# Hand-over from the expert tiles to the last layer: weight splits moved and halved, first groups by token tile, stores by 128 rows

### Which function is being tuned?

```python
def reference(**kwargs):
    attn_out = _attn_ref(**attn_kwargs)          # pooled queries, softmax attention, (2, 8, 576, 64)
    B, H, S, D = attn_out.shape
    x = np.ascontiguousarray(attn_out.transpose(0, 2, 1, 3)).reshape(B * S, H * D)   # (1152, 512)
    x = _moe_ref(x=x, **moe_kwargs)              # top 2 of 8 experts, F = 1024
    return _moe2_ref(x=x, **moe2_kwargs)

def _moe2_ref(x, w_in, w_out):                   # w_in (512, 2048), w_out (2048, 512)
    h = x @ w_in
    g = h * np.cos(h)
    return (g @ w_out).astype(np.float32)
```

### What was edited?

The first two pieces of w_out are split during the last expert tile, and the other two as four halves in groups 2 to 5 of the first block. Each token row's two gathers count on semaphores of their own, so that scaling waits for the first only. TensorE runs 38 matmuls on old data, whose result is not used, behind the last expert tile. Hidden groups 0 and 1 of the first block are computed by token tile (128 columns) instead of by block (384). At a block's first output group each bank waits for its own copy. The output is stored in nine parts of 128 rows instead of three of 384.

```diff
@@ -51,6 +51,8 @@
 NBLK = TT // BLK_T
 GRING = 4
 RING = 10
+HALF = 1024
+WARM_Y = 38
 NDIRECT = 3
 GATHERS = [(NDIRECT, 8), (8, 13), (13, SLOTS_T)]
 ROUND = 1.5 * 2.0 ** 23
@@ -193,6 +195,9 @@
         gather_in0 = sem("gather_in0")
         gather_in1 = sem("gather_in1")
         gather_in2 = sem("gather_in2")
+        second_in0 = sem("second_in0")
+        second_in1 = sem("second_in1")
+        second_in2 = sem("second_in2")
         xa_done = sem("xa_done")
         x2_done = sem("x2_done")
         ft_done = sem("ft_done")
@@ -216,6 +221,7 @@
         stage_in = (stage_in0, stage_in1)
         rows_in, slots_out = (rows_in0, rows_in1, rows_in2, rows_in3), (slots_out0, slots_out1)
         gather_in = (gather_in0, gather_in1, gather_in2)
+        second_in = (second_in0, second_in1, second_in2)
         first_in = (first_in0, first_in1, first_in2)
 
         ps = ctx.enter_context(nc.psum_tensor("ps", [P, 8, BANK], F32))
@@ -463,14 +469,15 @@
                 if j < 2:
                     sp.wait_ge(w_ready, WPIECES * (E + 1) + j - 1)
                 else:
-                    sp.wait_ge(gather_in2, 32)
+                    sp.wait_ge(second_in2, 16)
                     sp.wait_ge(ol_done, j - 1)
                 sp.dma_start(stage[:, j % 2, :].rearrange("p (c f) -> p c f", f=DM), part).then_inc(stage_in[j % 2], 16)
             for blk in range(NBLK):
-                sp.wait_ge(out_ev, BLK_T * (blk + 1))
-                sp.dma_start(out[blk * BLK:(blk + 1) * BLK, :].rearrange("(m p) n -> p m n", p=P), osb[:, :, :]
-                             ).then_inc(out_stored, 16)
-            sp.wait_ge(out_stored, 16 * NBLK)
+                for m in range(BLK_T):
+                    i = BLK_T * blk + m
+                    sp.wait_ge(out_ev, i + 1)
+                    sp.dma_start(out[i * P:(i + 1) * P, :], osb[:, m, :]).then_inc(out_stored, 16)
+            sp.wait_ge(out_stored, 16 * BLK_T * NBLK)
 
 
         @block.gpsimd
@@ -617,7 +624,7 @@
                     pl.indirect_dma_start(
                         out=yg[:, i % BLK_T, n, :], out_offset=None, in_=y_slots[:, :],
                         in_offset=bass.IndirectOffsetOnAxis(ap=pos2_u[:, i, n:n + 1], axis=0)
-                    ).then_inc(gather_in[i % BLK_T], 16)
+                    ).then_inc((gather_in, second_in)[n][i % BLK_T], 16)
 
 
         @block.scalar
@@ -746,10 +753,26 @@
                 act.wait_ge(y_ev, t + 1)
                 act.dma_start(y_slots[bass.ds(t * P, P), :], ys[:, :]).then_inc(y_stored, 16)
 
+            def high_out(j):
+
+                act.wait_ge(stage_in[j % 2], 16 * (2 * (E + 1) + j // 2 + 1))
+                sc.copy(W[:, 1, 0, j * WPIECE:(j + 1) * WPIECE], stage[:, j % 2, :]).then_inc(oh_done, 1)
+
+            def high_half(k):
+
+                j, part = divmod(k, 2)
+                act.wait_ge(stage_in[j], 16 * (2 * (E + 1) + 2))
+                at = 2 * WPIECE + k * HALF
+                sc.copy(W[:, 1, 0, at:at + HALF], stage[:, j, part * HALF:(part + 1) * HALF]).then_inc(oh_done, 1)
+
             def tile_steps(t, first=False, left=3, more=None, stored=0):
                 move_h(t)
                 if not first:
                     store_y(t - 1)
+                if left == 0:
+                    for j in range(2):
+                        high_out(j)
+                    sc.activation(sine[:, :], halfpi[:, :], ACT.Sin)
                 if left >= 1:
                     relu_a(t + 1)
                 if left >= 2:
@@ -771,7 +794,7 @@
 
             def scale_first(i):
 
-                act.wait_ge(gather_in[i % BLK_T], 32 * (i // BLK_T + 1))
+                act.wait_ge(gather_in[i % BLK_T], 16 * (i // BLK_T + 1))
                 first = yg[:, i % BLK_T, 0, :]
                 sc.activation(first, first, ACT.Copy, scale=rt2[:, i, 2:3]).then_inc(xa_done, 1)
 
@@ -806,16 +829,9 @@
                 for m in range(BLK_T):
                     act.wait_ge(bank_out, BLK_T * blk + m + 1)
                     if m == 0:
-                        at_least(act, out_stored, 16 * blk)
+                        at_least(act, out_stored, 16 * BLK_T * blk)
                     sc.copy(osb[:, m, :], ps[:, m, :]).then_inc(out_ev, 1)
 
-            def high_out(j):
-
-                act.wait_ge(stage_in[j % 2], 16 * (2 * (E + 1) + j // 2 + 1))
-                sc.copy(W[:, 1, 0, j * WPIECE:(j + 1) * WPIECE], stage[:, j % 2, :]).then_inc(oh_done, 1)
-
-            high_out(0)
-            sc.activation(sine[:, :], halfpi[:, :], ACT.Sin)
             for step in TILE_STEPS:
                 for i, part in step:
                     (scale_first, high_f)[part](i)
@@ -827,8 +843,8 @@
                 if g > 0:
                     high_g(g - 1, (f - 1) % F2C)
                 cos_of(g)
-                if blk == 0 and f in (1, 4, 7):
-                    high_out(1 + f // 3)
+                if blk == 0 and 2 <= f < 6:
+                    high_half(f - 2)
                 if blk + 1 < NBLK and 8 <= f < 8 + len(TILE_STEPS):
                     for i, part in TILE_STEPS[f - 8]:
                         (scale_first, high_f)[part](BLK_T * (blk + 1) + i)
@@ -1041,6 +1057,20 @@
             ve.tensor_copy(tok_u[:, :], ps[:, 3, 0:STW]).then_inc(tokens_done, 1)
 
 
+            def low_out(j):
+
+                dve.wait_ge(oh_done, j + 1)
+                ve.tensor_tensor(W[:, 1, 1, j * WPIECE:(j + 1) * WPIECE], stage[:, j % 2, :],
+                                 W[:, 1, 0, j * WPIECE:(j + 1) * WPIECE].bitcast(F32), ALU.subtract).then_inc(ol_done, 1)
+
+            def low_half(k):
+
+                j, part = divmod(k, 2)
+                dve.wait_ge(oh_done, 2 + k + 1)
+                at = 2 * WPIECE + k * HALF
+                ve.tensor_tensor(W[:, 1, 1, at:at + HALF], stage[:, j, part * HALF:(part + 1) * HALF],
+                                 W[:, 1, 0, at:at + HALF].bitcast(F32), ALU.subtract).then_inc(ol_done, 1)
+
             def low_x(t):
                 dve.wait_ge(xh_ev, t + 1)
                 ve.tensor_tensor(xl[:, :, :].rearrange("p c n -> p (c n)"), ps[:, 4, :],
@@ -1069,7 +1099,11 @@
                     relu_d(t + 1)
                 if left >= 2:
                     low_x(t + 2)
+                if left == 0:
+                    low_out(0)
                 move_y(t)
+                if left == 0:
+                    low_out(1)
 
             low_x(0)
             relu_d(0)
@@ -1086,7 +1120,7 @@
 
             def add_second(i):
                 dve.wait_ge(xa_done, i + 1)
-                dve.wait_ge(gather_in[i % BLK_T], 32 * (i // BLK_T + 1))
+                dve.wait_ge(second_in[i % BLK_T], 16 * (i // BLK_T + 1))
                 first = yg[:, i % BLK_T, 0, :]
                 ve.scalar_tensor_tensor(first, yg[:, i % BLK_T, 1, :], rt2[:, i, 3:4], first, ALU.mult, ALU.add
                                         ).then_inc(x2_done, 1)
@@ -1103,13 +1137,6 @@
                 ve.tensor_tensor(gl[:, f % GRING, :], gg[:, f % 2, :], gh[:, f % GRING, :].bitcast(F32), ALU.subtract
                                  ).then_inc(gl_done, 1)
 
-            def low_out(j):
-
-                dve.wait_ge(oh_done, j + 1)
-                ve.tensor_tensor(W[:, 1, 1, j * WPIECE:(j + 1) * WPIECE], stage[:, j % 2, :],
-                                 W[:, 1, 0, j * WPIECE:(j + 1) * WPIECE].bitcast(F32), ALU.subtract).then_inc(ol_done, 1)
-
-            low_out(0)
             for step in TILE_STEPS:
                 for i, part in step:
                     (add_second, low_f)[part](i)
@@ -1132,8 +1159,8 @@
                 at_least(dve, gh_done, g - 1)
                 at_least(dve, gl_done, g - 1)
                 ve.tensor_tensor(gg[:, f % 2, :], hp, cs[:, :], ALU.mult).then_inc(g_done, 1)
-                if blk == 0 and f in (1, 4, 7):
-                    low_out(1 + f // 3)
+                if blk == 0 and 2 <= f < 6:
+                    low_half(f - 2)
                 if blk + 1 < NBLK and 8 <= f < 8 + len(TILE_STEPS):
                     for i, part in TILE_STEPS[f - 8]:
                         (add_second, low_f)[part](BLK_T * (blk + 1) + i)
@@ -1382,11 +1409,21 @@
                     last = pe.transpose(ps[:, 6 + i % 2, c * P:(c + 1) * P], yg[:, i % BLK_T, 0, c * P:(c + 1) * P], ident[:, :])
                 last.then_inc(ft_done, 1)
 
+            def first_hidden(g, m):
+
+                cols = slice(m * P, (m + 1) * P)
+                dst = ps[:, 3 + g, cols]
+                for c in range(DC):
+                    w = [W[:, 0, part, c * F2 + g * P:c * F2 + (g + 1) * P] for part in range(2)]
+                    pe.matmul(dst, w[0], fh0[:, c, cols], start=(c == 0), stop=False)
+                    pe.matmul(dst, w[0], fl0[:, c, cols], start=False, stop=False)
+                    last = pe.matmul(dst, w[1], fh0[:, c, cols], start=False, stop=(c == DC - 1))
+                if m == BLK_T - 1:
+                    last.then_inc(h2_done, 1)
+
             def last_hidden(g, f):
 
```

(26 more changed lines are left out.)

### What did one profiled run look like?

The page is one execution under the profiler, slowest core; times in us unless marked ns, Lnnn a source line. Parts: engine busy times, 40 slices in busy tenths (PEclk is TensorE's granted clock), DMA queues, the critical chain, the costliest instruction groups (busy, mean ns, idle before and its releaser), DMA issues.

```text
span 903.4 us, 15065 instructions
## 1 busy us (share of the span) xinstructions
PE 833.0 (92%) x4712; PEld 735.5 (81%) x4713; DVE 483.8 (54%) x949; ACT 411.1 (46%) x748; POOL 485.7 (54%) x251
## 2 busy tenths in 40 slices
PE   5999999999999927999998999999937999999997
PEld 2799999999999825888886888888826888999896
DVE  4778877887788671222221222222224675676564
ACT  1677777777777621211121122111124665465544
POOL 6456545654565928879999999889231020000000
PEclk9999999999999957999999999999977999999999
DMA  4211121112140337696544545463333020000000
GB/s 107 79 41 41 52 66 39 39 45 72 39 160 1 122 118 235 231 315 218 162 162 164 176 150 173 141 186 129 116 92 132 33 64 6 36 1 1 36 1 35
DMA packets 51359, 90.73 MB, mean 100 GB/s; under 512 B 9280, under 2 KB 18496, under 8 KB 50816
## 3 DMA queue, kind: packets, MB, share of 16 engines
q1 hardware_dynamic: 40512, 65.55, 22.1%
q10 hardware_dynamic: 7376, 13.50, 4.3%
q0 software_dynamic: 3440, 11.27, 4.2%
HBM read 73.26 MB, written 17.06 MB: 100 GB/s over the span
## 4 chain that ended last, share of the span: by engine, by line
PE 85%; DVE 6%; ACT 3%; POOL 2%; issue 2%; DMA 1%; SPq 0%; POOLq 0%; DVEq 0%; ACTq 0%
PE ps L1307 10%; PE ps L1309 10%; PE ps L1308 10%; PE ps L1187 6%; PE ps L1217 4%; PE ps L1235 4%; PE ps L1233 4%; PE ps L1234 4%; PE ps L1218 4%; PE ps L1394 3%; PE ps L1409 3%; PE ps L1396 3%; PE ps L1395 3%; PE ps L1410 3%; PE ps L1411 3%; PE ps L1178 3%
## 5 line engine op out<-in xcount | busy, mean ns | idle before, releaser
L548 POOL TENSOR_TENSOR W<-stage,W 128x2048 fp32r<-128x2048 f32 x36 | 165.5, 4599 | 2.7
L882 DVE TENSOR_REDUCE mx<-ps 128x1 f32<-128x384 f32 x240 | 127.1, 550 | 25.4 <-PE ps L1187 25.4
L545 POOL TENSOR_TENSOR W<-stage,zcol 128x2048 fp32r<-128x2048 f32 x34 | 122.5, 3602 | 10.2 <-PE ps L1309 10.2
L894 DVE TENSOR_TENSOR pl__76<-ps,ph 128x576 fp32r<-128x576 f32 x144 | 107.9, 749 | 35.5 <-ACT ps L687 35.5
L682 ACT ACTIVATE ph<-ps 128x576 fp32r<-128x576 f32 x144 | 93.9, 652 | 50.9 <-PE ps L1218 50.0
L687 ACT ACTIVATE ps<-ps 128x576 f32<-128x576 f32 x144 | 93.4, 649 | 0.0
L1307 PE MATMUL ps<-W,xh 128*128 x200 | 82.1, 410 | 5.7 <-POOL W L548 3.7
L1187 PE MATMUL ps<-kt,qat 128*128 128x384 f32 x240 | 84.7, 372 | 2.4 <-DVE mx L882 1.4
L742 ACT CAST hh<-ps 128x512 fp32r<-128x512 f32 x50 | 26.9, 590 | 131.4 <-PE ps L1346 131.4
L1233 PE MATMUL ps<-ph,vs 128*65 128x288 f32 x288 | 86.0, 299 | 0.4 <-ACT ot L654 0.4
L1235 PE MATMUL ps<-ph,vs 128*65 128x288 f32 x288 | 84.9, 295 | 0.0
(11 more groups left out here) (177 smaller groups left out, 1950.7 us busy)
## 6 DMA issues: line engine op xcount, KB each, us to landing
stage<-in_moe_w_dram SPq DMA_DIRECT2D x32, 1024.0 KB, 5.1
y_slots<-ys ACTq DMA_DIRECT2D x25, 256.0 KB, 2.0
x_slots<-ring SPq DMA_DIRECT2D x22, 256.0 KB, 3.3
xs<-x_slots ACTq DMA_DIRECT2D x22, 256.0 KB, 3.0
kn<-in_k_dram SPq DMA_DIRECT2D x16, 288.0 KB, 3.3
vn<-in_v_dram SPq DMA_DIRECT2D x16, 288.0 KB, 2.8
qn<-in_q_dram SPq DMA_DIRECT2D x16, 256.0 KB, 3.3
stage<-in_moe_w_in_dram SPq DMA_DIRECT2D x4, 1024.0 KB, 5.1
```

The source lines that it names most:

```text
L545: pl.tensor_tensor(W[:, slot, 0, part], stage[:, j % 2, :], zcol[:, :].to_broadcast([P, WPIECE]), ALU.add).then_inc(wh_done, 1)
L548: pl.tensor_tensor(W[:, slot, 1, part], stage[:, j % 2, :], W[:, slot, 0, part].bitcast(F32), ALU.subtract).then_inc(w_ready, 1)
L882: ve.tensor_reduce(mx3[:, i:i + 1], ps[:, bank_of(hh, ("m", i)), 0:PIECE], AX_X, ALU.max).then_inc(m_ev, 1)
```

### How fast was the old version?

| | |
|---|---|
| time, median of 3 runs | 906.69 us (905.51 to 907.85) |
| the profiled execution's own time | 905.42 us |
| its span in the trace | 903.4 us |
| busy: TensorE matmul (PE), weight load (PEld) | 833.0 us (92%), 735.5 us (81%) |
| busy: VectorE (DVE), ScalarE (ACT), GpSimd (POOL) | 483.8, 411.1, 485.7 us |
| mean granted TensorE clock | 0.97 |
| chain that ended last, by engine | PE 85%, DVE 6%, ACT 3%, POOL 2%, issue 2%, DMA 1% |

### What did the forecast say?

TensorE was taken to wait for the hand-over, then each group's ScalarE and VectorE chain, and later to be nearly full. Hand-over and splits 4.9, boundaries 1.2 and end 1.6 sum to 7.7 from 906.7: 899.0 us, range 895.0 to 904.0.

### What happened to the run time?

Change in run time: -0.5%.

The changed kernel takes 901.08 us (median; 899.89 to 903.44) against 905.76 us of the kernel before on the same chips: a ratio of 0.995 (95% interval 0.9933 to 0.9967), faster by 4.7 us, half a per cent.

What follows compares the result with a forecast made beforehand.

Steps and rivals of the forecast that it cites:

- hand-over, up to the first rounding: Between last expert tile and last layer: first rounding starts at 686.0 instead of 686.71 us, 0.7 us won.
- weight splits, behind the first rounding: First block's groups: four with half pieces take 4.7 us each, eighth output group starts at 722.4 instead of 727.32; 4.2 won.
- banks waited for one by one: At the two block boundaries, where TensorE idles 0.8 us around one: waiting per bank gives back 1.2 us for both together.
- stores of 128 rows: At the end: last store shrinks from 768 to 256 KB, landing in 2.0 instead of 3.6 us, 1.6 us won.
- I take 686.0, a gain of 0.7.: Start of the first rounding, in the hand-over: about 685 us if warm, 686.0 with part of the stretch cold.
- a share for a cold part: Before the first rounding: part of the stretch may be cold, so 686.0 us is taken instead of about 685.
- the scaling: In the hand-over: scaling of token rows waits for its own gather only, 0.7 us less.
- the way to the other side: Hand-over: clock dropped by 675, 48 narrow matmuls at 0.28 us, first group complete near 693.4, time 907 us; slower 0.05.
- that gap: TensorE in the hand-over: old-data matmuls end near 672 us and little follows until 678, so part may be cold.

### Why was the prediction right, and where it was wrong?

The forecast was 899.0 us, a gain of 7.7 us, with a range of 895 to 904. Measured were 901.08 us, a gain of 4.7 us. The traces are cut at the last copy of an expert tile's result y and at the first rounding, ScalarE's first step on the first hidden group of the last layer. The first row below is what the whole change did ahead of the first rounding. Each other row is what the stretch behind it lost when that part alone was put back:

| term | forecast | measured |
|---|---|---|
| hand-over, up to the first rounding | 0.7 won | 2.8 lost |
| weight splits, behind the first rounding | 4.2 won | 3.7 won |
| banks waited for one by one | 1.2 won | 1.9 won |
| stores of 128 rows | 1.6 won | 1.5 won |
| sum | 7.7 won | 4.3 won |

(The traces differ by 4.2 from the copy of y on; the spans by 3.9, since that copy came 0.3 us later after the change.) The forecast was right in direction and range, and within 0.7 us in every row but the first.

**The main cause of the gain** is the splitting of w_out, taken out of the chain of waits. With it put back alone, the kernel took 908.11 us instead of 901.08: 3.7 us of it behind the first rounding, 1.9 us ahead of it, and 1.4 us ahead of the copy of y, where the traces differ from each other anyway. **What kept the gain at 4.7 us** is the new order of the first two hidden groups, which met the half clock and cost about 5 us. The forecast had the 3.7 us, from the length of a whole piece (1.90 + 2.29 us, against 1.04 + 1.23 of a half one) in a chain that otherwise repeats each 3.35 us; it took 4.7 us for a group with a half piece, which measured 4.86, and four times that difference covers the step from its 4.2 to 3.7. With two whole pieces in place of the four halves, 1.3 of the 3.7 us are lost again: most of it comes from one piece less in the chain, the rest from halving.

**The step that failed is the hand-over: "I take 686.0, a gain of 0.7."** The first rounding came at 689.82 us, 26.41 us after the last copy of y, where it had been 23.58. Two things were mis-sized, against each other: the order of the groups in its clock lost 5.2 us, all the rest of the hand-over won 2.4 (with the order put back alone, the first rounding came 21.17 us behind the copy of y, for 23.58 before the change). That the two partly cancel was luck; the sum of the forecast had neither.

- The clock. The forecast counted 48 narrow matmuls (128 columns) ahead of the first rounding at 0.11 us each, warm, with a share for a cold part. They ran 0.21 us apart throughout, with the granted clock at 0.50 (1.2 GHz) from 675 to 695 us. With extra matmuls on old data between the turns of tokens, and all useful work the same, the clock stayed at 1.0, the same 48 ran 0.11 us apart, and the kernel took 895.88 us, 5.2 less. With the first two groups computed by block (twelve wide matmuls ahead of the first rounding), at the half clock, it took 896.2, 4.9 less. So the new order of the first two groups is a loss of about 5 us in the clock that it meets. It is not the clock alone: a narrow matmul took 0.21 us at half clock where one of three times the columns took 0.32 (0.11 and 0.17 at full clock), so per column the narrow ones cost twice as much at either level. With old-data matmuls in the gaps and full clock throughout, the first rounding came 20.87 us behind the copy of y with narrow matmuls and 19.21 with wide ones: the order loses 1.7 us even there, as far as two kernels that differ in their old-data matmuls too can show it. The forecast had named the cold clock as the way to the other side (0.28 us each, 907 us); it came true in kind, with three quarters of the price, as a cold narrow matmul takes 0.21 us and not the quarter of four cold transposes.
- The gather. By the trace of before, the first row gather took 2.61 us and each other 0.95. The forecast took the hand-over up to the third turn as it was, but for the scaling. In fact the third turn of tokens (the transposes of the third token tile) came 15.17 us after the copy of y instead of 16.82, for the most part since VectorE's low part of the split, which had run beside that gather, now ends ahead of it. When that VectorE instruction was made to run beside the gather again, the gather took 2.35 us, the first rounding came 1.35 us later and the kernel took 902.67 us. The gather ends 0.84 us behind the VectorE instruction, before the change, in that run and with the splits put back. The Trainium skill, SBUF — State Buffer, section "SBUF: two separate sides", has VectorE and GpSimd share one pair of ports, which a VectorE instruction with two inputs in SBUF, if it starts first, holds to its end against a GpSimd one that reads SBUF. These traces agree in the order of the two, the VectorE instruction starting 0.50 to 0.78 us ahead and the gather ending behind it; that the ports are what it waits for, no run here shows. What the rest of the 2.4 us owes to the gathers' own semaphores is open too: they were never put back alone. In the two traces the first turn of tokens stands 4.05 us behind the end of the second gather's issue before and 3.46 after, 0.6 less, near the 0.7 of the forecast.

**The old-data matmuls do nothing as placed.** Without the 38 the kernel took 901.89 us, with them 901.08, and the first rounding came equally late (26.53 and 26.41 us after the copy of y). They end at 672 us; TensorE then has 0.66 us of work in 3 us, and the clock is down before the work that counts. The forecast had seen that gap, but counted only a share of the narrow matmuls as cold.

**Boundaries and stores** were about right. Before the change TensorE stood idle for 0.80 us at each of two block boundaries; with the wait for all three banks put back the kernel took 903.2 us, 1.86 us more by the trace. The forecast gave it 1.2 us; 1.6 are the idle time itself, and where the other 0.3 us come from is open. With the stores of 384 rows back it took 902.44 us, 1.54 us more by the trace: 3.6 us to land instead of 2.1.

**What the change could have been.** With the first two groups by block and matmuls on old data in each gap of the hand-over, the kernel took 893.89 us, a ratio of 0.9866 (0.9847 to 0.9885) to the kernel before: 19.21 us from the copy of y to the first rounding, the rest unchanged.

### What carries over to other kernels?

When an edit puts more, smaller matmuls on the critical path behind an idle stretch, price them at the half clock, and not by their columns: here 48 of 128 columns took 0.21 us each, one of 384 columns 0.32, and the finer order lost 5 us that the coarser one would have kept. Matmuls on old data help only where they reach up to the work that counts; 38 that ended 4 us too early were worth nothing measurable, 12 more in the gaps were worth 5.2 us. Taking one whole piece of side work (4.2 us long) out of a chain that sets the pace was worth 2.4 us, and it is worth looking at what else it ran beside: here, a gather.

### What did the runs show of the hardware that was not expected?

- Dense narrow matmuls did not bring the clock up. In the changed kernel 128-column fp32r matmuls, with four transposes among them, ran back to back from 675.98 to 692.14 us, 16 us, at a granted 0.50; it rose to 1.0 about 3 us after 384-column ones had begun. In the kernel with wide ones from 680.54 on, full clock was there by 686, with as much DMA traffic; and the narrow ones still ran at 0.50 from 690 to 692 us, where the DMA engines moved nothing. Once at 1.0, the same narrow ones ran for 7 us with the clock kept up. The Trainium skill, TensorE: Matmul & The Clock Gate, section "What's actually happening", says that activity releases the throttle; the wide matmuls agree, the narrow ones at half clock do not. What the chip counts as activity isn't shown here.
- Narrow fp32r matmuls cost more than their share of columns: 0.21 us for 128 columns against 0.32 for 384 at half clock, 0.11 against 0.17 at full clock. Why isn't shown.
- Gaps of one size ended differently: 1.80 us idle ahead of the first output group was followed by half clock in one kernel; 1.81 us at the same place in another, and 2.48 us in a third, were not.
- GpSimd's issue of an indirect gather took 0.96 us alone and 2.35 to 2.63 us when a 2.29 us VectorE instruction with two SBUF inputs ran beside it; in all three traces where it did, it ended 0.84 us behind that instruction.
